# Expert layers of a mixture-of-experts kernel: tiles of 512 rows in place of 256, one slice of the up projection per PSUM bank

### Which function is being tuned?

```python
X = np.fft.fft(np.fft.fft(x, axis=1), axis=2).real            # x: 8 x 3072 x 256
# twice: a gate (the first one on normalised rows, with tau), then
expert_idx = np.argmax(logits, axis=1)
gate_w = softmax(logits)[arange(N), expert_idx]
for e in range(8):
    mask = expert_idx == e
    h = np.maximum(x[mask] @ w1[e], 0.0)                      # 256 -> 1024, "up"
    out[mask] = gate_w[mask, None] * (h @ w2[e])              # 1024 -> 256, "down"
```

### What was edited?

Each expert layer has 59 tiles: 44 of four subtiles, 8 of two and 7 of one, in the order of `SIZES`; 199 subtiles a layer as before. In `up` each slice of 128 hidden units has a bank of its own over up to 512 columns, so the four banks serve twice per tile and a slice waits for the one four before it. `turn_x`, `turned_x` and `low_x` go in two halves through one bank: the first before `down`, the second after its first subtile. `down` does and releases one subtile after the other, in two banks by turns. Buffers of `xt` and `yr` are three in place of four, of the weight splits four in place of three (two pieces per full tile). The ranks of four subtiles are five matmuls. The table of tiles has a fourth class of segments and is built with more small steps on GpSimd and VectorE. The diff, cut to its core:

```diff
--- before.py
+++ after.py
 REC = DIM + 2
 GATE, TOKEN = DIM, DIM + 1
 NOWHERE = 262144
-GROUP = 16
-TAIL = 7
 FIELDS = 3
 ROW, EXPERT, CHANGED = range(FIELDS)
-SEGS = 3 * E
-EARLY = 15
-SETTLED = 8
+SEGS = 4 * E
+SIZES = (4,) * 14 + (4, 4, 2) * 2 + (4, 4, 1, 4, 4, 2) * 6 + (4, 4, 1)
+EARLY = 8
+SETTLED = 7
 SIN60 = 3 ** 0.5 / 2
...
-    FULLS = N // TILE
-    NG = FULLS // (GROUP - 1) + 1
-    NT = FULLS + TAIL
+    NT = len(SIZES)
+    QUADS, PAIRS, SINGLES = (SIZES.count(n) for n in (4, 2, 1))
     LAYER = E * WCOLS
     PARTS = LAYER // WCH // (8 * B)
-    PIECES = 11
-    SPLIT = 498
-    STRIDE = (LAYER - PIECES * SPLIT) // (NG - 2)
+    SPLIT = 512
+    SPARE = 1024
     GW = E + DIM
     DOWN = FC * GW
     WIDE = W2 + DOWN
...
-        def halves(u):
-
-            t = u % NT
-            return 1 if t % GROUP == GROUP - 1 or t == NT - 1 else 2
+        def size(u):
+
+            return SIZES[u % NT]
+
+        def subs(u):
+
+            return sum(size(v) for v in range(u))
 
         def routed(u):
...
-        def low_x(dve, u):
-
-            n = halves(u)
+        def low_x(dve, u, c):
+
+            n = size(u)
             w = n * P
-            dve.wait_ge(xT_high_done, u + 1)
-            nc.vector.tensor_tensor(xT_low[:, :, 0:w], xbank[:].rearrange("p (c t) -> p c t", c=2)[:, :, 0:w],
-                                    xT_high[:, :, 0:w].bitcast(f32), ALU.subtract).then_inc(xT_ready, 1)
-            dve.wait_ge(x_in[u % 4], 16 * (u // 4 + 1))
-            if u >= 4:
-                dve.wait_ge(y_scaled, u - 3)
-            nc.vector.tensor_copy(meta[:, u % 4, 0:n, :], xt[:, u % 4, 0:n, GATE:REC]).then_inc(meta_ready, 1)
-
-        def low_relu(dve, u, i):
-
-            w = halves(u) * P
-            dve.wait_ge(hT_high_done, 4 * u + i + 1)
-            nc.vector.scalar_tensor_tensor(hT_low[:, u % 2, 2 * i:2 * i + 2, 0:w],
-                                           hbank[i][:].rearrange("p (c t) -> p c t", c=2)[:, :, 0:w], 0.0,
-                                           hT_high[:, u % 2, 2 * i:2 * i + 2, 0:w].bitcast(f32),
+            dve.wait_ge(xT_high_done, 2 * u + c + 1)
+            nc.vector.tensor_tensor(xT_low[:, c, 0:w], xbank[:, 0:w], xT_high[:, c, 0:w].bitcast(f32), ALU.subtract).then_inc(xT_ready, 1)
+            if c == 1:
+                dve.wait_ge(x_in[u % 3], 16 * (u // 3 + 1))
+                if u >= 4:
+                    dve.wait_ge(y_scaled, subs(u - 3))
+                nc.vector.tensor_copy(meta[:, u % 4, 0:n, :], xt[:, u % 3, 0:n, GATE:REC]).then_inc(meta_ready, 1)
+
+        def low_relu(dve, u, f):
+
+            w = size(u) * P
+            dve.wait_ge(hT_high_done, FC * u + f + 1)
+            nc.vector.scalar_tensor_tensor(hT_low[:, u % 2, f, 0:w], hbank[f % 4][:, 0:w], 0.0, hT_high[:, u % 2, f, 0:w].bitcast(f32),
                                            ALU.max, ALU.subtract).then_inc(hT_ready, 1)
...
         def experts_vector(dve, last_gates):
 
+            nc.vector.memset(onehot2[:, 4, :], 0.0)
             for u in range(U):
-                if u + 1 < U:
-                    low_relu(dve, u + 1, 0)
-                if 1 <= u <= NT:
-                    router(dve, u - 1, 0)
-                if u + 1 < U:
-                    for i in range(1, 4):
-                        low_relu(dve, u + 1, i)
-                if u + 2 < U:
-                    low_x(dve, u + 2)
+                for f in range(FC):
+                    if u + 1 < U:
+                        low_relu(dve, u + 1, f)
+                    if f == 1 and 1 <= u <= NT:
+                        router(dve, u - 1, 0)
                 if u == 0:
                     last_gates()
+                if u + 2 < U:
+                    low_x(dve, u + 2, 0)
                 if 1 <= u <= NT:
                     router(dve, u - 1, 1)
+                if u + 2 < U:
+                    low_x(dve, u + 2, 1)
...
-        def turned_x(act, u):
-
-            w = halves(u) * P
-            act.wait_ge(x_turned, u + 1)
-            nc.scalar.activation(xT_high[:, :, 0:w], xbank[:].rearrange("p (c t) -> p c t", c=2)[:, :, 0:w],
-                                 ACT.Copy).then_inc(xT_high_done, 1)
-            act.wait_ge(xT_high_done, u + 1)
-            nc.scalar.activation(xT_top[:, :, 0:w], xT_high[:, :, 0:w].bitcast(f32), ACT.Copy).then_inc(xT_top_done, 1)
-
-        def relu(act, u, i):
-
-            w = halves(u) * P
-            act.wait_ge(h_ready, 4 * u + i + 1)
-            nc.scalar.activation(hT_high[:, u % 2, 2 * i:2 * i + 2, 0:w], hbank[i][:].rearrange("p (c t) -> p c t", c=2)[:, :, 0:w],
-                                 ACT.Relu).then_inc(hT_high_done, 1)
+        def turned_x(act, u, c):
+
+            w = size(u) * P
+            act.wait_ge(x_turned, 2 * u + c + 1)
+            nc.scalar.activation(xT_high[:, c, 0:w], xbank[:, 0:w], ACT.Copy).then_inc(xT_high_done, 1)
+            act.wait_ge(xT_high_done, 2 * u + c + 1)
+            nc.scalar.activation(xT_top[:, c, 0:w], xT_high[:, c, 0:w].bitcast(f32), ACT.Copy).then_inc(xT_top_done, 1)
+
+        def relu(act, u, f):
+
+            w = size(u) * P
+            act.wait_ge(h_ready, FC * u + f + 1)
+            nc.scalar.activation(hT_high[:, u % 2, f, 0:w], hbank[f % 4][:, 0:w], ACT.Relu).then_inc(hT_high_done, 1)
 
         def experts_scalar(act, last_exps):
 
+            def scale(u, s):
+
+                m, lead, step_w = shape(u)
+                g = subs(u) + s
+                act.wait_ge(y_ready, g + 1)
+                nc.scalar.activation(yr[:, u % 3, s, 0:step_w], ybank[g % 2][:, 0:step_w], ACT.Copy,
+                                     scale=meta[:, u % 4, s, 0:1]).then_inc(y_scaled, 1)
             for u in range(U):
-                m, lead, step_w = shape(u)
                 if u + 1 < U:
-                    for i in range(4):
-                        relu(act, u + 1, i)
+                    for f in range(FC):
+                        relu(act, u + 1, f)
                 if u == 0:
                     last_exps()
                 if 1 <= u <= NT:
-                    n = halves(u - 1)
+                    n = size(u - 1)
                     act.wait_ge(route2, (u - 1) * RS + 3)
                     nc.scalar.activation(exp2[:, 0:n, :], shift2[:, 0:n, :], ACT.Exp).then_inc(exp_done, 1)
                 if u + 2 < U:
-                    turned_x(act, u + 2)
...
-                act.wait_ge(y_ready, u + 1)
+                    turned_x(act, u + 2, 0)
                 act.wait_ge(meta_ready, u + 1)
-                if u >= 4:
-                    act.wait_ge(stored[u % 4], stored_before(u))
-                for s in range(halves(u)):
-                    y = nc.scalar.activation(yr[:, u % 4, s, 0:step_w], ybank[s][:, 0:step_w], ACT.Copy,
-                                             scale=meta[:, u % 4, s, 0:1])
-                y.then_inc(y_scaled, 1)
-
-        def turn_x(pe, u):
-
-            pe.wait_ge(x_in[u % 4], 16 * (u // 4 + 1))
-            if u:
-                pe.wait_ge(xT_ready, u)
-            for c in range(2):
-                for s in range(halves(u)):
-                    turned = nc.tensor.transpose(xbank[:, c * TILE + s * P:c * TILE + (s + 1) * P],
-                                                 xt[:, u % 4, s, c * P:(c + 1) * P], ident[:])
+                if u >= 3:
+                    act.wait_ge(stored[u % 3], stored_before(u))
+                scale(u, 0)
+                if u + 2 < U:
+                    turned_x(act, u + 2, 1)
+                for k in pieces_of(u - 1):
+
+                    act.wait_ge(raw2_in[k % 4], 16 * (k // 4 + 1))
+                    if k >= 4:
+                        act.wait_ge(split2_stored[k % 4], 32 * (k // 4))
+                    nc.scalar.activation(high2[k % 4][:], raw2[k % 4][:], ACT.Copy).then_inc(high2_done, 1)
+                for s in range(1, size(u)):
+                    scale(u, s)
+
+        def turn_x(pe, u, c):
+
+            if c == 0:
+                pe.wait_ge(x_in[u % 3], 16 * (u // 3 + 1))
+            if u or c:
+                pe.wait_ge(xT_ready, 2 * u + c)
+            for s in range(size(u)):
+                turned = nc.tensor.transpose(xbank[:, s * P:(s + 1) * P], xt[:, u % 3, s, c * P:(c + 1) * P], ident[:])
...
         def up(pe, u):
 
-            w = halves(u) * P
-            pe.wait_ge(xT_ready, u + 1)
-            pe.wait_ge(xT_top_done, u + 1)
+            w = size(u) * P
+            pe.wait_ge(xT_ready, 2 * u + 2)
+            pe.wait_ge(xT_top_done, 2 * u + 2)
             pe.wait_ge(up_in[u % 2], 32 * (u // 2 + 1))
-            for i in range(4):
-                if u:
-
-                    pe.wait_ge(hT_ready, 4 * u + i - 3)
-                pieces = [(f, c, hbank[i][:, (f % 2) * TILE:(f % 2) * TILE + w], c * FF + f * P)
-                          for f in (2 * i, 2 * i + 1) for c in range(2)]
-
-                for f, c, h, at in pieces:
```

(137 more changed lines are left out.)

299 lines of the change are left out of this document (156 added, 143 removed).

### What does the profiler show before the change?

One profiled execution on the slowest core, in us unless ns is written; L12 is line 12 of the kernel. 1 busy time (PEld: TensorE's weight loads), 2 busy tenths in 40 slices (PEclk: granted clock), 3 DMA queues, 4 the chain that ended last, 5 costly groups with the idle time before them and its releaser, 6 DMA issues. The chain is left out here.

```text
span 2774.9 us, 62957 instructions
## 1 busy us (share of the span) xinstructions
PE 2661.3 (96%) x22942; PEld 2416.6 (87%) x22942; DVE 1283.0 (46%) x3886; ACT 1161.7 (42%) x2463; POOL 636.2 (23%) x645
## 2 busy tenths in 40 slices
PE   6788887999999999999999999999999999999998
PEld 5777777999999999999999899999999999999997
DVE  8888883544444444444444443233233333332332
ACT  3654654444444434344344333333333334333332
POOL 2456554311111111111111111111111111111111
PEclk9998999999999999999999999999999999999999
DMA  9678865567545363535534142662522514163320
GB/s 294 175 205 237 231 177 187 155 219 259 192 164 183 94 250 97 181 113 171 189 109 162 52 140 78 220 246 83 204 69 75 204 47 140 47 246 112 100 86 29
DMA packets 253656, 431.58 MB, mean 156 GB/s; under 512 B 41742, under 2 KB 193059, under 8 KB 238628
## 3 DMA queue, kind: packets, MB, share of 16 engines
q1 hardware_dynamic: 225028, 351.62, 40.0%
q0 software_dynamic: 28320, 75.94, 8.0%
HBM read 768.41 MB, written 133.29 MB: 325 GB/s over the span
## 5 line engine op out<-in xcount | busy, mean ns | idle before, releaser
L1275 DVE SCALAR_TENSOR_TENSOR hT_low<-vbank,hT_high 128x512 bf16<-128x512 f32 (+1 forms) x412 | 276.4, 671 | 1133.6 <-ACT hT_high L1391 1133.6
L1422 ACT ACTIVATE yr<-rbank,meta 128x264 f32<-128x264 f32 (+1 forms) x206 | 98.3, 477 | 766.5 <-PE midbank L1477 743.9
L1253 POOL DMA_INDIRECT records<-yr,idx x199 | 193.5, 972 | 947.6 <-DVE idx L1333 809.6
L1253 POOL DMA_INDIRECT out<-yr,idx x199 | 193.5, 972 | 931.1 <-ACT yr L1422 887.0
L1475 PE MATMUL rbank<-down_high,hT_low 128*128 128x264 bf16 (+1 forms) x1648 | 385.5, 279 | 0.0
L1275 DVE SCALAR_TENSOR_TENSOR hT_low<-rbank,hT_high 128x512 bf16<-128x512 f32 (+1 forms) x412 | 277.2, 673 | 234.2 <-ACT hT_high L1391 234.1
L1477 PE MATMUL rbank<-down_low,hT_high 128*128 128x264 bf16 (+1 forms) x1648 | 382.0, 272 | 0.0
L1454 PE MATMUL vbank<-xT_low,up_high 128*128 128x256 bf16 (+1 forms) x1648 | 376.7, 272 | 0.0
L1454 PE MATMUL rbank<-xT_low,up_high 128*128 128x256 bf16 (+1 forms) x1648 | 376.5, 272 | 0.0
L1456 PE MATMUL vbank<-xT_top,up_low 128*128 128x256 bf16 (+1 forms) x1648 | 371.7, 269 | 0.0
L1456 PE MATMUL rbank<-xT_top,up_low 128*128 128x256 bf16 (+1 forms) x1648 | 371.7, 269 | 0.0
(11 more groups left out here) (229 smaller groups left out, 4377.7 us busy)
## 6 DMA issues: line engine op xcount, KB each, us to landing
up_high<-w_high SPq DMA_DIRECT2D x206, 1024.0 KB
down_high<-w_high SPq DMA_DIRECT2D x103, 1056.0 KB
up_low<-w_low SPq DMA_DIRECT2D x206, 512.0 KB
down_high<-w_high SPq DMA_DIRECT2D x103, 1024.0 KB
down_low<-w_low SPq DMA_DIRECT2D x103, 528.0 KB
down_low<-w_low SPq DMA_DIRECT2D x103, 512.0 KB
xt<-records SPq DMA_DIRECT2D x192, 258.0 KB, 3.2
raw<-in_weights SPq DMA_DIRECT2D x66, 249.0 KB, 3.2
```

Of the source, the lines that this page charges most:

```text
L1253: pool.indirect_dma_start(target, bass.IndirectOffsetOnAxis(idx[:, u % 4, s:s + 1], 0), yr[:, u % 4, s, lead:lead + width], None, bounds_c ...
L1275: nc.vector.scalar_tensor_tensor(hT_low[:, u % 2, 2 * i:2 * i + 2, 0:w], hbank[i][:].rearrange("p (c t) -> p c t", c=2)[:, :, 0:w], 0.0, h ...
L1422: y = nc.scalar.activation(yr[:, u % 4, s, 0:step_w], ybank[s][:, 0:step_w], ACT.Copy, scale=meta[:, u % 4, s, 0:1])
```

### How long did it take before?

| | us |
|---|---|
| median of 3 runs | 2770.29 (2770.04 to 2770.32) |
| profiled execution, its own time | 2776.64 |
| its span in the trace | 2774.9 |
| TensorE busy | 2661.3 (96%), 22942 matmuls |
| TensorE weight loads (beside the matmuls) | 2416.6 (87%) |
| VectorE busy | 1283.0 (46%) |
| ScalarE busy | 1161.7 (42%) |
| GpSimd busy | 636.2 (23%) |
| mean granted TensorE clock | 0.985 of full speed |
| moved by DMA | 431.58 MB |

### Did it help?

New time over old: 1.0076, so slower.

The changed kernel takes 2790.16 us (2785.13 to 2792.31, 4 runs) against 2770.16 us of the kernel before on the same chip; the ratio is 1.0076, 95% interval 1.0063 to 1.0089. It is about 20 us slower, where 2738 us was forecast. Run a second time on another occasion, the same kernel stood at 1.0088 (1.0061 to 1.0114). A ratio that is given with its interval is the one on record; it is not exactly the quotient of the two medians beside it.

What follows compares the result with a forecast made beforehand. TensorE was taken to bound the kernel, idle only a few microseconds. 2770.3 us less 53 for wide columns plus 22 for waits gave 2739, with slightly cheaper ranks 2738 us; range 2716 to 2764.

Steps and rivals of the forecast that it cites:

- 53 us gained by wide columns: Up projection: 512 columns per weight load in place of 256 give back 0.30 us for each of 2 x 88 pairs.
- 22 us lost in waits: Behind tiles of one subtile, up of the next tile waits for the second half of x: 1.7 us, 13 places.
- I expect 0.30 back for each pair of subtiles: Up projection: of 0.34 us excess in four groups a tile, 0.30 returns per pair of subtiles now in a quad.
- excess of 0.085 us: Up group of twelve 256-column matmuls: 1.37 us against 1.28 for its columns, mostly f32 weight load too long to hide.
- Reading 0.14 us for an f32 matmul: Up group's four f32 matmuls: 0.56 us to the first bf16 start, 0.14 each against 0.107, taken as weight load.
- Four banks give a slice 3.8 us: Within up: four banks leave 3.8 us for evictions of 0.60 and 0.69 us, so no wait there.
- The strongest way to slower: Up excess is per column or type switch: 10 us back, new waits, also inside up, cost 30; 2790 us; slower 0.09.

### Why was the prediction wrong?

Forecast was 2738 us, from 53 us gained by wide columns and 22 us lost in waits; it came out at 2790. The wait that it priced came as priced; the gain was not there, and further waits came on top. Of the 52 us between forecast and measurement 34 are the missing gain, and most of the rest are the waits told below.

The step that failed first is "I expect 0.30 back for each pair of subtiles", 53 us in all; the up projection gave back 0.12 a pair, 22 us. The excess of 0.085 us that a group of twelve up matmuls showed over its columns at 2.4 GHz was taken as weight loads which 256 columns cannot hide. Of it, 0.02 us is the price of columns: they cost about 0.423 ns each at the granted 2.4 GHz, not 0.417, at any width. Another 0.0125 us is the change between f32 and bf16 (with the kernel before cut into groups of half the length, as many matmuls took 0.05 us more per tile and the kernel 10 us more), and the wide form has as many such changes per column. The rest, 0.054, goes with the number of matmuls and weight loads, and half of it went: 0.027 us of the 0.085. Whether that part is the loads or the matmuls themselves no run tells apart. Reading 0.14 us for an f32 matmul was part of the error: the profile shows the first f32 start only 0.03 us after the last bf16 start, so the four are given time that belongs to the bf16 matmul in front of them. With the 512 columns alone undone, back to 256, the changed kernel took 0.53 to 0.65% more, 15 to 18 us. That is the whole value of the wide columns. Per cycle of four subtiles the profiles show 22.71 us before and 22.59 after in the second layer, 23.35 and 23.04 in the first, some 19 us in all: 22 of up and 6 of cheaper ranks, less 9 that down and the transposes between its subtiles took.

The loss was forecast well where it was looked at. Behind a tile of one subtile the second half of the transposed x has nothing to hide behind: 2.02 us where 0.35 is usual, 13 times, 21.7 us; the forecast said 22. Turning both halves before down there, with a free output bank for the second, made the expert stage 22.4 us shorter (2335.3 to 2312.9, before the change 2314.0) and took 0.54 to 0.66% off the timed ratio, 15 to 18 us, leaving 1.0022. This is the main cause of the measured outcome: new waits of TensorE worth 22 us, set against a gain of 19 instead of 53, so that every further wait is net loss.

These further waits the prediction did not see. From the same timelines, after against before: small tiles dearer in up and down by some 6 us (an up of one subtile takes 4.18 us where it took 3.68 in the first layer, 3.76 in the second); outputs scaled late because ScalarE stood before a weight piece that DMA brought late, some 6 us; the start, some 6 us (transposes of the second tile 4.36 us instead of 2.30, the up after it 13.75 where 10.82 is usual, with the granted clock at 0.50 from 460 to 463 us where the kernel before had 1.00); the table sum between the layers, waited for 5.1 us instead of 2.5, and the slower up behind it, together 3 us; and 2.7 us at the end. Added up, 22 + 6 + 6 + 6 + 3 - 19 = 24 us for a stage that grew by 21.3, so these sizes hold to a few us. "Four banks give a slice 3.8 us" was right for full tiles: their up took 10.80 to 10.84 us, except the first and the one behind the table sum. For tiles of one subtile most of the excess stands in the first layer, where VectorE does the router's steps after the second slice; TensorE's waits there name the low part of the hidden rows.

The strongest way to slower that the prediction named, an excess by column or by switch of type that gives only 10 us back, and new waits of 30, at 2790 us, names the time to the us and the right kinds of cause. That the time agrees so closely is luck: the terms were a gain of 19, not 10, and losses of some 43, not 30, and they err in opposite directions. It had been given too small a chance. What the trace of before could have told: the down projection costs 5.64 us for 48 matmuls of 264 columns in the first layer and 5.48 for 48 of 256 in the second. Each is 0.0075 us over its columns at 2.4 GHz, at both widths; weight loads that 256 columns just fail to hide would have left less at 264.

The 2.7 us at the end show in the timeline of GpSimd's stores, first before the change, then after it:

```profile
2762.50 0.97 POOL L1253 DMA_INDIRECT out<-yr,idx  x1 [6.88 <-ACT yr L1422]
2763.78 0.97 POOL L1253 DMA_INDIRECT out<-yr,idx  x1 [0.30 <-issue]
2766.09 0.97 POOL L1253 DMA_INDIRECT out<-yr,idx  x1 [1.34 <-ACT yr L1422]
```

```profile
2775.74 0.97 POOL L1287 DMA_INDIRECT out<-yr,idx  x1 [10.21 <-issue]
...
2780.86 0.98 POOL L1287 DMA_INDIRECT out<-yr,idx  x1 [0.30 <-issue]
```

Before, the last store was free to start when its output was scaled. After, it is the fifth in a row, 1.28 us apart, because in the program a tile's stores wait until all its subtiles are scaled, four in the last full tile.

What stays open: with the small tiles' waits gone, 0.2% (about 6 us) against the kernel before remain in the timed runs, while the expert stage is as long as before; 2.7 us of them are the end. Placing ScalarE's weight pieces behind the last scale of a tile took 5.7 us of waits away and brought one of 7.3 for a table, and the ratio stood at 1.0026, so it does not settle the rest. The place of the first up, 441 to 467 us in the profiles, is not resolved to 6 us either. The same gap stands in the step before: freeing the small tiles' waits made the stage 22 us shorter in the profiles and the kernel 15 to 18 us faster in the timed runs.

### What carries over to other kernels?

Before counting a matmul's excess over its columns as weight load, measure its parts from start-to-start distances over whole groups: by column, by matmul, by change of type; here wider operands gave back only a part of the second. A tile list with a few short tiles needs its own check of what each short tile still covers: a pipeline step that is hidden behind one subtile's work in a long tile is bare at the end of a short one. Where TensorE has no idle time, a new wait costs its full length, so set it against the gain per tile; and larger tiles make the first tile, the last stores and each late input coarser too.

### What did the hardware show beside that?

A wait of 5.1 us was followed by TensorE at half its clock; after one of 2.5 us it was so in one run and not in another. Stretches of the changed kernel (columns: stretch, its length, busy time and count of PE, PEld, DVE, ACT and POOL, granted clock, DMA share, GB/s):

```profile
1524.00:1531.00 7.00, 2.35 (x21) 1.83 (x19) 4.73 (x30) 1.98 (x4) 3.90 (x4) 0.85 0.25 47
1531.00:1533.00 2.00, 1.40 (x4) 0.76 (x6) 0.40 (x2) 0.00 (x0) 0.00 (x0) 0.50 1.01 365
1533.00:1535.00 2.00, 1.89 (x5) 0.98 (x4) 0.00 (x0) 0.37 (x1) 0.00 (x0) 0.50 0.00 0
1535.00:1537.00 2.00, 2.00 (x9) 0.91 (x8) 0.69 (x1) 0.64 (x2) 0.00 (x0) 0.80 0.00 0
1537.00:1540.00 3.00, 3.00 (x16) 1.51 (x14) 2.39 (x12) 1.38 (x3) 0.00 (x0) 1.00 0.00 0
```

The granted clock is 0.50 (1.2 GHz) after the wait and back at 1.00 (2.4 GHz) from 1537; the up in between took 12.75 us, where 10.82 is usual. The kernel before, in the same place:

```profile
1549.00:1556.00 7.00, 4.49 (x43) 3.75 (x40) 5.04 (x32) 2.31 (x5) 1.94 (x2) 1.00 0.12 42
```

It waited 2.5 us there and kept 1.00. The kernel before with its up groups cut in half waited 2.5 us in the same place, with the same busy time in the stretch, and did lose it:

```profile
1558.00:1565.00 7.00, 4.49 (x43) 3.70 (x41) 5.41 (x32) 2.46 (x6) 1.94 (x2) 0.95 0.14 48
1565.00:1571.00 6.00, 6.00 (x29) 4.79 (x28) 1.69 (x10) 0.96 (x2) 0.00 (x0) 0.50 0.26 66
```

The up behind it took 8.47 us where 5.58 is usual. So the length of a wait alone does not say whether the clock falls; a wait of this size can cost 3 us more or nothing, and the profile has to be looked at. The 12 waits of 1.4 us behind small tiles cost the changed kernel no clock: all lie between 500 and 1450 us or between 1600 and 2765 us, and the granted clock is 1.00 in both stretches.

On the price of a matmul, the Trainium skill, page "TensorE: Matmul & The Clock Gate", section "Back-to-back issue gap", gives N / 2.4 + 2.5 ns at full clock for a single matmul by itself. For bf16 the traces agree: 0.11 us at 256 columns and 0.22 at 512, against 109 and 216 ns worked out by the page's formula. The section's other figure, about 131 ns per matmul of 512 columns in a stream of weight loads and matmuls, does not fit this case, which is such a stream and takes 0.22 us.
